# Routing logits computed by groups of 128 channels in four column groups of TensorE

### What does this kernel compute?

```python
def attn(q, k, v, centroids):          # q, k, v: 2 x 8 x 768 x 64 (batch, heads, tokens, head dim)
    ...                                # q and k attend only inside a shared nearest centroid
    return softmax(where(same_cluster, q @ k.T / 8, -1e9)) @ v

x = attn(...).transpose(0, 2, 1, 3).reshape(1536, 512)

def moe(x, w_gate, w1, w2):            # w_gate 512 x 8, w1 8 x 512 x 1024, w2 8 x 1024 x 512
    logits = x @ w_gate                # 1536 x 8, full float32
    expert_idx = argmax(logits, 1)
    gate_w = softmax(logits)[range(1536), expert_idx]
    for e in range(8):
        m = expert_idx == e
        out[m] = gate_w[m, None] * (relu(x[m] @ w1[e]) @ w2[e])
    return out

h = x @ w_in                           # 512 -> 2048
out = (relu(h) + alpha * minimum(h, 0)) @ w_out
```

### Which lines change?

X is turned by group of 128 channels and batch row (8 chunks: n = batch row * 4 + group): six transposes, one per token tile, then one copy of 768 columns (six chunks by ScalarE, two by VectorE). For the logits w_gate, padded to 32 columns, is now the stationary operand; four matmuls write to four groups of 32 PSUM partitions, each with 32 of every tile's 128 tokens as its 192 moving columns. The result is expert by token in 32x32 blocks, and VectorE turns it back by one transpose of 32x32 blocks per batch row. Chunks n = 4 to 6 are turned and multiplied in the first block, before the barrier; only chunk 7 stays in block2. The high parts of the later tiles are made for channels 0 to 383 in the first block, those of channels 384 to 511 by one instruction in block2; most of the low parts move behind the logits of chunk 7. The six filling matmuls (WARM4) are gone. First-place one-hots of the first six tiles move from the first block to block2. The second normalisation of the last pair of heads runs in the middle of the scan. The diff, without allocations and semaphores:

```diff
@@ -43,10 +43,10 @@
 BIG = float(2 ** 60)
 SBUF_AT, SBUF_END = 16512, 229344
 WARM0, WARM1, WARM3 = 10, 18, 3
-WARM4 = 6
 QK1 = 112
 QK2 = 96
 NH = B * H
+LG = 32
 def program(nc, q, k, v, centroids, w_gate, w1, w2, w_in, w_out, alpha, out):
@@ -194,10 +195,9 @@
         Q_first, K_first = sb("Q_first", [P, T, 2 * D]), sb("K_first", [P, T, 2 * D])
         place[0] = rows_at
         early_x_lo = sb("early_x_lo", [P, T, DM], F32R)
-        XT = [sb(f"XT{i}", [P, DM]) for i in range(2)]
-        assert place[0] <= tail_at, place[0]
-        place[0] = tail_at
-        wg = sb("wg", [P, KD, P])
+        XT = [sb(f"XT{i}", [P, T, P]) for i in range(2)]
+        wg = sb("wg", [P, KD, LG])
+        lg_t = sb("lg_t", [P, T, LG])
         rl = sb("rl", [P, NT, NE])
         rex = sb("rex", [P, NT, NE])
         rpr = sb("rpr", [P, NT, NE])
@@ -388,21 +391,38 @@
             body(NPAIR - 2, True, True, False)
             body(NPAIR - 1, True, False, False)
-        def transpose_tile(pe, u):
-            if u >= 4:
-                pe.wait_ge((s_xta, s_xtd)[u % 2], (u - 4) // 2 + 1)
-            for c in range(KD):
-                mm = pe.transpose(psS[:, u % 4, c * P:(c + 1) * P],
+        ACT_CHUNKS = (0, 2, 4, 5, 6, 7)
+        DVE_CHUNKS = (1, 3)
+        LATE = (KD - 1) * P
+        def copied(eng, n):
+            if n in ACT_CHUNKS:
+                eng.wait_ge(s_xta, ACT_CHUNKS.index(n) + 1)
+            else:
+                eng.wait_ge(s_xtd, DVE_CHUNKS.index(n) + 1)
+        def transpose_chunk(pe, n):
+            if n >= 2:
+                copied(pe, n - 2)
+            b, c = n // KD, n % KD
+            for t in range(T):
+                u = b * T + t
+                mm = pe.transpose(psS[:, 2 * (n % 2) + t // 3, (t % 3) * P:(t % 3 + 1) * P],
                                   X[:, u * DM + c * P:u * DM + (c + 1) * P], ident[:, :])
             mm.then_inc(s_xtp, 1)
-        def logits(pe, u):
-            pe.wait_ge((s_xta, s_xtd)[u % 2], u // 2 + 1)
-            for c in range(KD):
-                mm = pe.matmul(psD[:, NE * u:NE * u + P], XT[u % 2][:, c * P:(c + 1) * P],
-                               wg[:, c, :], start=(c == 0), stop=(c == KD - 1))
-            mm.then_inc(s_lg, 1)
+        def logits(pe, n):
+            copied(pe, n)
+            b, c = n // KD, n % KD
+            if n == KD:
+                pe.wait_ge(s_lgt, 1)
+            for i in range(P // LG):
+                mm = pe.matmul(psD[LG * i:LG * i + LG, T * LG * b:T * LG * (b + 1)], wg[:, c, :],
+                               XT[n % 2][:, :, LG * i:LG * i + LG], start=(c == 0), stop=(c == KD - 1))
+            mm.then_inc(s_lgc, 1)
         def count_tokens(pe, tiles, steps):
@@ -435,17 +457,28 @@
                                stop=(u == NT - 1 and c % 2 == 1))
             return mm
-        def copy_tile_even(act, u):
-            act.wait_ge(s_xtp, u + 1)
-            if u >= 2:
-                act.wait_ge(s_lg, u - 1)
-            nc.scalar.activation(XT[0][:, :], psS[:, u % 4, :], ACT.Copy).then_inc(s_xta, 1)
-        def copy_tile_odd(dve, u):
-            dve.wait_ge(s_xtp, u + 1)
-            if u >= 3:
-                dve.wait_ge(s_lg, u - 1)
-            nc.vector.tensor_copy(XT[1][:, :], psS[:, u % 4, :]).then_inc(s_xtd, 1)
+        def in_banks(ap):
+            return ap.rearrange("p (h t) n -> p h t n", h=2)
+        def turned(n):
+            return psS[:, 2 * (n % 2):2 * (n % 2) + 2, 0:HALF].rearrange("p h (t n) -> p h t n", n=P)
+        def copy_chunk_act(act, n):
+            act.wait_ge(s_xtp, n + 1)
+            if n >= 2:
+                act.wait_ge(s_lgc, n - 1)
+            nc.scalar.activation(in_banks(XT[n % 2][:, :, :]), turned(n), ACT.Copy).then_inc(s_xta, 1)
+        def copy_chunk_dve(dve, n):
+            dve.wait_ge(s_xtp, n + 1)
+            if n >= 2:
+                dve.wait_ge(s_lgc, n - 1)
+            nc.vector.tensor_copy(in_banks(XT[n % 2][:, :, :]), turned(n)).then_inc(s_xtd, 1)
+        def turn_logits(dve, b):
+            dve.wait_ge(s_lgc, KD * (b + 1))
+            nc.vector.transpose(lg_t[:, :, :].rearrange("p t e -> p (t e)"),
+                                psD[:, T * LG * b:T * LG * (b + 1)]).then_inc(s_lgt, 1)
         def per_tile(ap, lo, hi):
             return ap[:, lo:hi].unsqueeze(2).broadcast_to([P, hi - lo, NE])
@@ -462,8 +495,8 @@
         def one_hots(dve, lo, hi):
-            lg = psD[:, lo * NE:hi * NE].rearrange("p (u e) -> p u e", e=NE)
-            dve.wait_ge(s_lg, hi)
+            lg = lg_t[:, :, 0:NE]
+            dve.wait_ge(s_lgt, hi // T)
             routed(dve, nc.vector.tensor_reduce(rmax[:, lo:hi], lg, AX.X, ALU.max))
             routed(dve, nc.vector.tensor_tensor(rl[:, lo:hi, :], lg, per_tile(rmax, lo, hi), ALU.subtract))
             nc.vector.scalar_tensor_tensor(rpr[:, lo:hi, :], rl[:, lo:hi, :], 0.0, ex_prio[:, lo:hi, :],
@@ -473,7 +506,7 @@
             routed(dve, nc.vector.tensor_tensor(roh[:, lo:hi, :], ex_prio[:, lo:hi, :], per_tile(rmax, lo, hi),
                                                  ALU.is_equal))
-        def scan_tiles(dve, tiles, count):
+        def scan_tiles(dve, tiles, count, between=None):
             dve.wait_ge(s_cnt, count)
             dve.wait_ge(s_rpad, 2)
@@ -487,17 +520,29 @@
                     routed(dve, nc.vector.tensor_tensor(b[:, 8:8 + tiles, :], a[:, 8:8 + tiles, :],
                                                         a[:, 8 - d:8 - d + tiles, :], ALU.add))
                     upto = b[:, 8:8 + tiles, :]
+                if between is not None and d == 2:
+                    between()
             routed(dve, nc.vector.tensor_tensor(rank[:, 0:tiles, :], upto, from_here, ALU.add))
             return upto
-        def place_first(dve, lo, at, oh, done):
+        def first_places(dve, lo, at):
             routed(dve, nc.vector.scalar_tensor_tensor(at[:, :], rank[:, lo:lo + T, 0], 1.0, roh[:, lo:lo + T, 0],
                                                        ALU.add, ALU.mult))
-            for t in range(T):
-                nc.vector.tensor_scalar(oh[:, t, :], ramp[:, :], at[:, t:t + 1], None,
-                                        ALU.is_equal).then_inc(done, 1)
+        def place_first(at, oh, t, done):
+            nc.vector.tensor_scalar(oh[:, t, :], ramp[:, :], at[:, t:t + 1], None,
+                                    ALU.is_equal).then_inc(done, 1)
+        def late_lo(dve, t):
+            dve.wait_ge(s_lxh, t + 1)
+            u = T + t
+            nc.vector.tensor_tensor(late_x_lo[:, t, 0:LATE], X[:, u * DM:u * DM + LATE],
+                                    late_x_hi[:, t, 0:LATE].bitcast(F32), ALU.subtract).then_inc(s_lxl, 1)
+        def last_chunk(ap):
+            return ap[:, T * DM:NT * DM].rearrange("p (t n) -> p t n", n=DM)[:, :, LATE:DM]
         COUNT_STEPS = 4 + 5 + 1
         EARLY_STEPS = COUNT_STEPS + 6
@@ -801,35 +846,36 @@
             out_tiles(0, 2).then_inc(s_pvo, 1)
-            pe.wait_ge(s_exp, T * NH - 1)
+            turn_probs(NH - 1, T - 2)
             pe.wait_ge(s_o, NPAIR)
+            transpose_chunk(pe, 0)
+            pe.wait_ge(s_exp, T * NH)
+            transpose_chunk(pe, 1)
+            turn_probs(NH - 1, T - 1)
+            turn_out(NH - 2)
             pe.wait_ge(s_dotn, NPAIR)
             pe.wait_ge(s_wg, 16)
-            transpose_tile(pe, 0)
-            transpose_tile(pe, 1)
-            turn_probs(NH - 1, T - 2)
             logits(pe, 0)
-            pe.wait_ge(s_exp, T * NH)
-            transpose_tile(pe, 2)
-            turn_out(NH - 2)
             logits(pe, 1)
-            transpose_tile(pe, 3)
-            turn_probs(NH - 1, T - 1)
-            for u in range(2, T):
-                logits(pe, u)
-                if u + 2 < T:
-                    transpose_tile(pe, u + 2)
+            transpose_chunk(pe, 2)
+            transpose_chunk(pe, 3)
             pe.wait_ge(s_pt, T * NH)
             pe.wait_ge(s_v[1], 16 * NPAIR)
             pe.wait_ge(s_o, NH - 1)
             out_tiles(1, 0)
-            count_tokens(pe, T, 4)
+            logits(pe, 2)
+            logits(pe, 3)
             out_tiles(1, 1)
             out_tiles(1, 2).then_inc(s_pvo, 1)
-            gather_first(pe, 0)
+            count_tokens(pe, T, 4)
+            transpose_chunk(pe, KD)
+            transpose_chunk(pe, KD + 1)
             turn_out(NH - 1)
-            gather_first(pe, 1)
+            logits(pe, KD)
+            transpose_chunk(pe, KD + 2)
+            logits(pe, KD + 1)
+            logits(pe, KD + 2)
         @block.scalar
         def _(act):
@@ -924,13 +975,17 @@
                 slot(j, 1, prev, nxt, nxt2)
             over_pairs(act, body)
-            copy_tile_even(act, 0)
             keep_probs(NH - 1, 1, T - 2)
-            copy_tile_even(act, 2)
+            copy_chunk_act(act, 0)
             keep_probs(NH - 1, 1, T - 1)
-            copy_tile_even(act, 4)
             keep_early(4)
+            copy_chunk_act(act, 2)
```

(95 more changed lines are left out.)

### Where does the old version spend its time?

The page is one execution under the profiler, slowest core; times in us unless marked ns, Lnnn a source line. Parts: engine busy times, 40 slices in busy tenths (PEclk is TensorE's granted clock), DMA queues, the critical chain, the costliest instruction groups (busy, mean ns, idle before and its releaser), DMA issues.

```text
span 745.8 us, 11842 instructions
## 1 busy us (share of the span) xinstructions
PE 727.3 (98%) x4303; PEld 594.8 (80%) x4303; DVE 432.9 (58%) x763; ACT 369.3 (50%) x668; POOL 134.7 (18%) x131
## 2 busy tenths in 40 slices
PE   7999999999999999999999999999999999999996
PEld 6766666666666689999999999888888888888884
DVE  6765756657565668987888888962514225050320
ACT  4876677666767833677676675550222103120111
POOL 2202202022020004450000000130423214241231
PEclk9999999999999999999999999999999999999999
DMA  8674656656577228568666666410010000100001
GB/s 188 153 175 116 161 134 155 164 124 161 136 216 225 64 44 314 198 154 320 229 217 220 232 227 227 176 51 1 1 42 15 0 1 1 49 9 1 0 15 42
DMA packets 66368, 92.42 MB, mean 124 GB/s; under 512 B 34086, under 2 KB 37094, under 8 KB 66326
## 3 DMA queue, kind: packets, MB, share of 16 engines
q1 hardware_dynamic: 63862, 85.15, 38.9%
q0 software_dynamic: 2304, 6.31, 2.2%
q10 hardware_dynamic: 160, 0.39, 0.2%
HBM read 58.89 MB, written 12.60 MB: 96 GB/s over the span
## 4 chain that ended last, share of the span: by engine, by line
PE 61%; DVE 1%; issue 0%; ACT 0%; POOL 0%; DVEq 0%
PE psVD L1421 6%; PE psS L1378 6%; PE psS L1488 6%; PE psS L1487 6%; PE psS L1489 6%; PE psVD L1422 3%; PE psM L1504 3%; PE psVD L1504 3%; PE psM L1505 3%; PE psVD L1505 3%; PE psVD L1506 3%; PE psM L1506 3%; PE psS L1379 3%; PE psVD L403 1%; PE psS L1347 1%; PE psM L1321 1%
## 5 line engine op out<-in xcount | busy, mean ns | idle before, releaser
L1945 DVE TENSOR_SCALAR tmin<-psS,alpha_c 128x512 f32<-128x512 f32 x48 | 36.0, 751 | 148.2 <-PE psS L1489 147.8
L1031 DVE TENSOR_REDUCE neg_max<-psS 128x1 f32<-128x768 f32 x96 | 91.5, 954 | 47.4 <-PE psS L680 46.4
L1989 POOL TENSOR_TENSOR g_lo<-gf,g_hi 128x512 fp32r<-128x512 f32 x48 | 62.1, 1293 | 287.3 <-ACT g_hi L1674 287.1
L1674 ACT ACTIVATE g_hi<-gf 128x512 fp32r<-128x512 f32 x48 | 30.3, 632 | 162.3 <-DVE gf L1948 162.3
L858 ACT ACTIVATE PT<-psM 128x768 f32<-128x768 f32 x96 | 77.9, 812 | 61.8 <-PE psM L690 57.1
L511 DVE TENSOR_TENSOR w_lo<-w_raw,w_hi 128x1024 fp32r<-128x1024 f32 x88 | 104.7, 1217 | 2.3 <-ACT w_hi L507 2.3
L507 ACT ACTIVATE w_hi<-w_raw 128x1024 fp32r<-128x1024 f32 x88 | 90.4, 1053 | 0.9 <-DMA w_raw<-in_moe_w 0.9
L867 ACT ACTIVATE Pq<-psS,neg_max 128x768 f32<-128x768 f32 x96 | 86.1, 897 | 3.9 <-DVE neg_max L1031 3.3
L690 PEld LDWEIGHTS psM<-ident,Pq 128*128 128x128 f32 x576 | 63.4, 141 | 30.0 <-issue 16.8
L690 PE MATMUL psM<-ident,Pq 128*128 128x128 f32 x576 | 81.0, 277 | 5.2 <-ACT PT L858 5.0
L1488 PE MATMUL psS<-y_lo,w_hi 128*128 128x512 f32 x188 | 74.4, 396 | 0.0
(11 more groups left out here) (285 smaller groups left out, 1365.5 us busy)
## 6 DMA issues: line engine op xcount, KB each, us to landing
w_raw<-in_moe_w SPq DMA_DIRECT2D x18, 2048.0 KB
xs_slots<-zero SPq DMA_DIRECT2D x8, 768.0 KB, 5.5
K<-Kh SPq DMA_DIRECT2D x30, 192.0 KB, 2.8
w_raw<-in_moe_w_in SPq DMA_DIRECT2D x2, 2048.0 KB, 7.6
w_raw<-in_moe_w_out SPq DMA_DIRECT2D x2, 2048.0 KB, 10.8
Q<-Qh SPq DMA_DIRECT2D x16, 192.0 KB, 2.6
Q<-Qh SPq DMA_DIRECT2D x32, 96.0 KB, 2.4
Q<-Ql SPq DMA_DIRECT2D x16, 192.0 KB, 3.3
```

The source lines that it names most:

```text
L1031: nc.vector.tensor_reduce(neg_max[:, t:t + 1], psS[:, b:b + 2, 0:HALF], AX.XY, ALU.max, negate=True).then_inc(s_nm, 1)
```

### How long did it take before?

| | before |
|---|---|
| time, median of 3 | 748.32 us (747.68 to 748.76) |
| time of the profiled execution | 747.52 us, span 745.8 us |
| PE busy | 727.3 us (98%) |
| DVE, ACT, POOL busy | 432.9, 369.3, 134.7 us |
| granted TensorE clock, mean | 0.998 of full speed |
| share of the chain of waits that is PE | 61% (DVE 1%) |
| routing: from the first transpose of X to the first expert matmul | 257.28 to 293.82 us |

### Did it help?

The kernel needs nearly the same time, 0.24% less.

| | before | after |
|---|---|---|
| time, median of 20 | 748.82 us | 747.00 us (743.62 to 749.23) |
| ratio to before, 95% interval | | 0.9976 (0.9965 to 0.9987) |
| profiled execution | 747.52 us, span 745.8 us | 746.76 us, span 745.0 us |
| PE busy | 727.3 us | 722.5 us |
| first expert matmul | 293.82 us | 287.06 us |

What follows compares the result with a forecast made beforehand. The prediction took TensorE to bound the kernel from the first transpose of X to the end. Removing 11.0 us of its work and giving back 4.0 us left 7.0 us, hence 741.3 us, range 738.5 to 745.0.

Steps and rivals of the forecast that it cites:

- The size of the gain in routing: Up to the first expert matmul: 11.0 us of TensorE work removed, 4.0 us given back, leaving 7.0 us.
- Removed: In the routing: old logit matmuls 12.7 us and fillers 1.5 us out, new logits 3.2 us in; net 11.0 us.
- The new logits: In the routing: 8 chunks with column groups side by side, estimated 0.40 us a chunk, 3.2 us in all.
- Given back by new waits: Before the experts: TensorE waits for VectorE's second count, late one-hots and low parts, first block and barrier; 4.0 us.
- the moved low-part subtractions: Behind the ranks: VectorE's subtractions of 0.64 us each, beside late one-hots, make TensorE wait some 1.5 us.
- The step that failed: Behind the routing: experts and final network keep TensorE busy, so the 7.0 us saved comes off the end.
- The rival: Routing to second expert: serial column groups, late gather, then late scatter and weight loads; 751 us, chance of slower 0.04.
- the scattered token rows: At the next experts: first load issued at 302.2 us, first transpose at 310.6 us, so they shouldn't bind.
- the case of a late gather: Before the experts: VectorE's moved work delays the gather by several us more, making second-expert scatter and weight loads late.
- the removed fillers: In the routing: the filling matmuls taken out, counted as 1.5 us less TensorE work.

### Why was the prediction wrong?

Forecast were 741.3 us, 7.0 us less than before; measured were 747.0 us, 1.8 us less (ratio 0.9976). The main cause: TensorE did start the experts 6.8 us earlier, but lost 6.1 us of this lead again behind that point, 3.0 us to a wait for VectorE and a fall of its clock behind it, 2.1 us to weights that came late, 0.9 us to a stop at a branch. The sum had no term for any of them.

**The size of the gain in routing was right, in part by luck.** Forecast was that TensorE would reach the experts 7.0 us earlier; it was 6.76 us (287.06 against 293.82 us). The terms were off in both directions, and the errors nearly cancelled. Removed were to be 11.0 us: the old logits' matmuls and the filling matmuls, less the new logits. Taken from one matmul's start to the next, the old logits held TensorE for 11.05 us, not 12.7 us (their busy time includes the last one's way through the array); the fillers 1.27 us. The new logits take 3.6 us against an estimate of 3.2. So 11.05 + 1.27 - 3.6 = 8.7 us were taken out, not 11.0. Given back by new waits was put at 4.0 us and came to 2.3: 1.1 us more idle, the rest in somewhat slower transposes, gathers and turns. That is 6.4 us; the other 0.3 us of the lead were there before the routing began. TensorE's wait for the moved low-part subtractions is 0.2 us, not the 1.5 us supposed.

**The step that failed: since experts and a final network keep TensorE busy to the end, time taken out of the routing comes off the end.** The prediction added "as far as no other engine makes it wait", but priced such waits only up to the first expert matmul and put everything behind it at nothing. Of 6.8 us of lead 0.7 us was left at the last stage in the traced run. What followed had no wait of TensorE before because TensorE came late; the other engines and the DMA queues were only just ahead of it (ScalarE already waited 0.3 and 0.6 us for weights). With the lead it ran into them one after the other:

1. *Expert 0's low part and the clock, 3.0 us.* This is the largest single loss. TensorE came for the low part of expert 0's input 1.3 us before VectorE, busy with slot arithmetic, had made it. The idle stretch brought the granted clock down to half for 3.4 us, though the matmuls behind it had all they needed; from the first expert matmul to there the lead went from 6.8 to 3.8 us. Filling that one stretch with five dummy matmuls, without shortening it, kept the clock up and took the kernel from 0.9976 to 0.9922 of before (743.3 us, interval 0.9899 to 0.9945), 4.0 us of gain for five matmuls. That is shown for the clock's fall; the 4.0 us contain more than its 1.6 us, since that traced run was also spared the next two losses, and why it was is open. Over the 20 runs of the changed kernel the mean clock of a run goes with its time: the seven at 0.996 took 745.2 us on average, the six at 0.990 748.8 us. One fall of 3.4 us is 0.002 of the mean, so the six had two or more falls besides this one; where, no trace shows.
2. *Weights that land late, 2.1 us.* ScalarE waited 1.2 and 1.9 us for weights of experts 2 and 3, and TensorE behind it lost 0.9 and 1.2 us of lead. The 2 MB of expert 2's second layer took 14.0 us to land, because GpSimd scatters the gate values in twelve transfers of 8-byte rows at that time. With nine small VectorE steps moved behind expert 0's low part, the wait there and the clock's fall were gone (0.9942, 745.5 us), but the moved steps cost 1.1 us of lead later in expert 0 and these weights another 1.7 us. With the scatters at another time the same load landed in 8.3 to 8.7 us in five traces, against 12.7 to 16.0 us beside them in five, and no lead was lost at this place. Where they were put next, another expert's weights came late, TensorE waited 3.2 us, and the kernel took 749.1 us (1.0008 of before); the kernel before took 752.9 us (1.0056) with them there. So the meeting of scatters and loads is shown as the cause of expert 2's part. Expert 3's part has the same origin by another way, read from the trace alone: its load was issued only when the scatters had landed.
3. *The branch into the last stage, 0.9 us.* TensorE stood for 1.5 us at the program's branch, where it didn't before. With VectorE's steps moved and the scatters behind all expert weights the lead reached this place at 6.4 us and was cut to 1.8 us by a stop of 3.7 us and the clock's fall behind it: 745.3 us, 0.9975 of before, no better than the change alone. Restoring six fillers as well, which shifts the code, halved the stop and didn't end it. The cause isn't shown by an experiment. But in all eleven traces a 16 KB load of TensorE's instructions starts near this place; the six with a stop go on 2.6 to 3.3 us after its start, and in the five without one (at most 0.1 us) it started 2.7 us or more before the last expert matmul. Before, it started 6.3 us ahead, with the change 0.9 us.

**The rival was looked for at the wrong place.** The prediction did ask whether the experts' supply would bind, but checked only the scattered token rows, issued 8 us ahead of their use. It named late weight loads only for the case of a late gather, and didn't check the weights and the gate scatters for an early one. It also counted the removed fillers as pure gain, without asking whether a new idle stretch would bring down the clock; restoring them alone on the changed kernel wasn't tried. Their absence by itself doesn't bring the clock down: with VectorE's steps moved it stayed up there without them.

By the Trainium skill, page "DMA: Bandwidth & Descriptors", section "Queues, rings and completion order", each DMA engine goes round between the queues that have work, packet by packet. The landing times of 8.3 to 8.7 us without the scatters and 12.7 to 16.0 us beside them agree with it. By the Trainium skill, page "Runtime: NRT & Kernel Launch", section "Instruction fetch mechanics", a taken branch to code outside the loaded pages waits for a fetch. The instruction loads and the stops at the branch agree with it; no run here moves such a load by itself.

### What carries over to other kernels?

A lead won in the middle of a kernel is worth only what the slowest supplier behind it can follow; "TensorE never waits there" is a statement about the old arrival times. List for each later buffer when its data was ready, not only who waited. Where TensorE will newly wait for a microsecond or two, allow for the clock's fall with it, and fill the stretch if it can't be closed: here that was worth at least as much as shortening it (0.9922 against 0.9942, with overlapping intervals). Look for a time for many tiny scatters at which no weight load with little slack runs; of the two times tried here one was worse (1.0008) and one gave nothing on the whole (0.9975). Where a stop has no releaser in the profile, look at the instruction queues among the DMA queues.

### What did the runs show that was not expected?

- A wait of 1.3 us was followed by 3.4 us at half clock, and so were waits of 1.8, 2.5, 3.2 and 3.7 us: the second loss can be as large as the first. But it needn't come: waits of 1.5 to 1.7 us at the branch and one of 2.8 us for weights were followed by none.
- Issuing a weight load 7.8 us earlier (322.14 against 329.91 us) made the kernel no faster (746.3 against 745.5 us), and the load that was needed first and ran beside it took 16.0 in place of 14.8 us.
- Moving twelve small scatters by 57 us cost the kernel before 0.56%, and moving them behind all the weights made it 0.1% faster.
- Four float32 matmuls in four column groups with 192 columns (eight records) took 0.40 us together, where one float32 matmul of 128 columns over the full width held TensorE for 11.05 / 48 = 0.23 us.
